# Output weights read from every fourth column of their rows instead of from 128 neighbouring ones

## The diff under test

The weights of the y product of bank `o` are the 128 columns o, o + 4, o + 8, ... of a row of `w_out`, where they were the columns 128 o to 128 o + 127. In float32 two neighbouring weight columns of a load then lie 16 bytes apart in the row of a partition, where they were 4 bytes apart. Bank `o` holds output feature 4 p + o on partition p, where it held 128 o + p. `A_block` loads rows 4 p + c of `w1` and `w2` on partition p, where it loaded rows 128 c + p, so that the second block multiplies the same pairs.

```diff
--- before.py
+++ after.py
@@ -309,7 +309,7 @@
         def A_block(half, kk, row, col):
 
             c = 2 * col + kk
-            return (moe2_w1, moe2_w2)[row].rearrange("k (s n) -> s k n", n=C)[half][c * P:(c + 1) * P, :]
+            return (moe2_w1, moe2_w2)[row].rearrange("(p c) (s n) -> s c p n", c=KM, n=C)[half, c]
 
         def W_block(kk, row, col):
 
@@ -984,7 +984,7 @@
                 for m in range(3):
                     pe.wait_ge(*((sq_hi, 1), (sq_hi, 1), (sq_split, 1))[m])
                     for o in range(KM):
-                        cols = slice(o * P, (o + 1) * P)
+                        cols = slice(o, C, KM)
                         w, moving = ((X_hi, v_hi), (X_lo, v_hi), (X_hi, v_lo))[m]
                         last = nc.tensor.matmul(ps_y[:, o, :], w[:, 0, cols], moving[:, 0, :], start=m == 0,
                                                 stop=False)
```

## What the kernel has to compute

```python
def reference(**kwargs):
    attn_out = _attn_ref(x, state)                  # 8 batches, 512 + 32 rows each, 8 heads x 64
    x = attn_out.transpose(0, 2, 1, 3).reshape(B * S, H * D)   # 4352 tokens x 512
    x = _moe_ref(x=x, **moe_kwargs)
    return _moe2_ref(x=x, **moe2_kwargs)

def _moe_ref(x, w_in, w_out):                       # w_in 512 x 2048, w_out 2048 x 512
    h = np.maximum(x @ w_in, 0.0)
    return (h * h @ w_out).astype(np.float32)

def _moe2_ref(x, w1, w2, w3, w_out):                # 512 x 1024 (w1, w2), 1024 x 1024, 1024 x 512
    a = x @ w1
    b = x @ w2
    h = a * b @ w3
    return (h @ w_out).astype(np.float32)
```

## Where the time went without the edit

| | |
|---|---|
| time before, median of 3 runs | 1179.85 us (1178.62 to 1180.55) |
| profiled execution, its time | 1178.21 us |
| its span in the trace | 1176.6 us |
| granted TensorE clock, mean of the span | 0.994 of 2.4 GHz |
| busy: PE / PE weight load / VectorE / ScalarE / GpSimd | 1157.5 / 961.9 / 750.7 / 517.4 / 103.4 us |
| DMA | 225.22 MB, mean 191 GB/s |

### One profiled run, no edit

How to read it: one execution, slowest core, us unless ns; L and a number is a source line. 1 busy time by engine, 2 the same in 40 slices (tenths; PEclk the granted TensorE clock), 3 DMA queues, 4 the chain that set the end, 5 groups by cost and what they waited for, 6 DMA issues and landing times.

```text
span 1176.6 us, 16359 instructions
## 1 busy us (share of the span) xinstructions
PE 1157.5 (98%) x6089; PEld 961.9 (82%) x6089; DVE 750.7 (64%) x1107; ACT 517.4 (44%) x896; POOL 103.4 (9%) x146
## 2 busy tenths in 40 slices
PE   9977999999999999999999999999999999999999
PEld 7865878878787887878888988888888888888888
DVE  6874758476675847667544656784577568654562
ACT  6773645454454545445444422262236224522242
POOL 0001122021121202112000000000000000000000
PEclk9998999999999999999999999999999999999999
DMA  9698784542627354263221358456845684665454
GB/s 340 222 344 253 217 286 127 182 159 86 227 85 245 89 182 157 87 217 115 82 71 41 131 212 308 177 191 264 309 161 200 250 300 155 230 222 197 161 210 166
DMA packets 66397, 225.22 MB, mean 191 GB/s; under 512 B 6816, under 2 KB 10400, under 8 KB 58144
## 3 DMA queue, kind: packets, MB, share of 16 engines
q1 hardware_dynamic: 51184, 171.46, 41.1%
q0 software_dynamic: 15152, 52.96, 13.9%
HBM read 162.53 MB, written 61.87 MB: 191 GB/s over the span
## 4 chain that ended last, share of the span: by engine, by line
PE 97%; DMA 2%; issue 1%; SPq 0%; ACT 0%; DVE 0%; ACTq 0%
PE ps_y L856 55%; PE ps_h L856 28%; PE ps_t L856 10%; PE ps_t L879 1%; PE ps_t L903 1%; DMA raw<-g_scratch 1%; DMA g_scratch<-v_raw 1%; PE ps_y L933 1%; PE ps_t L893 1%; PE ps_y L948 0%; PE ps_h L933 0%; PE ps_t L933 0%; DMA raw<-in_w_T 0%; SPq L593 0%; SPq L622 0%
## 5 line engine op out<-in xcount | busy, mean ns | idle before, releaser
L856 PE MATMUL ps_y<-v_hi,X_hi 128*128 128x512 f32 (+1 forms) x572 | 217.9, 381 | 0.0
L856 PE MATMUL ps_y<-v_lo,X_hi 128*128 128x512 f32 (+1 forms) x572 | 215.7, 377 | 0.0
L856 PE MATMUL ps_y<-v_hi,X_lo 128*128 128x512 f32 (+1 forms) x572 | 215.6, 377 | 0.0
L1515 DVE TENSOR_TENSOR t<-t 128x512 f32<-128x512 f32 (+1 forms) x144 | 95.2, 661 | 150.7 <-ACT t L1312 150.6
L1312 ACT ACTIVATE t<-ps_h 128x512 f32<-128x512 f32 (+1 forms) x144 | 82.6, 574 | 194.6 <-PE ps_h L856 193.8
L856 PE MATMUL ps_y<-X_hi,s_odd 128*128 128x512 f32 x448 | 140.7, 389 | 0.0
L1216 ACT CAST v_hi<-t 128x512 fp32r<-128x512 f32 (+1 forms) x144 | 86.2, 599 | 101.5 <-DVE t L1515 101.5
L1515 DVE TENSOR_TENSOR v_lo<-t,v_hi 128x512 fp32r<-128x512 f32 (+1 forms) x144 | 95.5, 663 | 52.1 <-ACT v_hi L1216 40.2
L856 PEld LDWEIGHTS ps_y<-v_hi,X_hi 128*128 128x128 f32 x572 | 107.4, 188 | 25.9 <-issue 6.1
L856 PEld LDWEIGHTS ps_y<-v_hi,X_lo 128*128 128x128 f32 x572 | 107.4, 188 | 20.0
L856 PEld LDWEIGHTS ps_y<-v_lo,X_hi 128*128 128x128 f32 x572 | 107.4, 188 | 19.1
(11 more groups left out here) (272 smaller groups left out, 2090.9 us busy)
## 6 DMA issues: line engine op xcount, KB each, us to landing
top<-s_scratch SPq DMA_DIRECT2D x16, 1792.0 KB, 7.3
s_odd<-s_scratch SPq DMA_DIRECT2D x16, 1792.0 KB, 7.3
GA<-w_scratch SPq DMA_DIRECT2D x19, 1024.0 KB, 5.2
raw<-g_scratch SPq DMA_DIRECT2D x64, 256.0 KB
GB<-w_scratch SPq DMA_DIRECT2D x9, 1024.0 KB, 6.4
x_f<-in_x_T SPq DMA_DIRECT2D x32, 256.0 KB, 4.2
raw<-in_moe_w_in SPq DMA_DIRECT2D x32, 256.0 KB
x_t<-in_x_tok SPq DMA_DIRECT2D x8, 1024.0 KB, 8.3
```

The lines of the kernel that those rows point to most:

```text
L856: mm = nc.tensor.matmul(dst, w, m, start=first and n == 0, stop=last and n == 2, skip_group_check=onto)
L1515: return nc.vector.tensor_tensor(dst, a, b, op)
```

## On the chip

Slower: a run takes 3.2% more time than it did.

The changed kernel took 1217.51 us (median of 3 runs, 1217.09 to 1218.26) against 1179.85 us before: a ratio of 1.032, 95% interval 1.030 to 1.034, or 37.7 us more. The span in the trace is 1216.6 us, 40.0 us longer, with the same number of instructions in the same order on every engine, the same DMA packets and the same mean granted clock, 0.994.

A forecast was written before the change was run, and what follows sets the result against it. The prediction took TensorE's y products to bound the kernel; its terms summed to 0 us, 1,180 us, plus 1 us for the 192 narrow products, giving 1,181 us, range 1,177 to 1,200.

The forecast's parts named there:

- TensorE bounds the kernel there: Where the change acts, the chain of waits is the y products for 55% of the span, starting every 0.23 us without gap.
- No instruction more, and the loads into the w1 and w2 blocks add 0: The change removes no instruction; four loads into the w1/w2 blocks keep 2 KB runs and take other rows: 0 us.
- A load's record of 0.19 us is mostly latency, and a load occupies its path for at most 0.12 us: Weight loads of y products: narrow products start 0.12 us apart beside 0.19 us records, so adjacent columns occupy at most 0.12 us.
- The 1,536 wide products stay at their pitch if the spacing adds less than 0.11 us: y products of 512 columns: the load stays under the 0.23 us product before it, if spacing adds under 0.11 us.
- 1 us for the 192 narrow products: y products of 256 columns in the state block: 1 us put on top of the 1,180 us sum.
- The strongest other side, a doubled load, 1,218 us: Load occupancy doubles to 0.24 us: about 23 us in state block, 15 us elsewhere, about 1,218 us; slower overall 0.30.

## Review

### Why the prediction was wrong

**The main cause.** The change makes TensorE read the y weights with every column alone in its 16 bytes. With the reordered rows of w1 and w2 alone the kernel took 1179.4 us against 1179.1; so all of the 37.7 us is the spaced weight load. It has two prices, 22 us in the state block, whose products stream 256 columns each (narrow ones), and 16 us in the eight batches, whose products stream 512 (wide ones).

**First price, 22 us: the load becomes the limit of the narrow products.** Its record grew from 0.188 to 0.310 us or more. In the state block, where the stationary weights change after each 256 streamed columns, products then started 233.1 ns apart in place of 117.9: 192 x 115.2 ns = 22.1 us. With only these 192 loads spaced the kernel took 1201.2 us, 22.1 us over its kernel before. That distance follows the load and not the 256 columns that are streamed: with every third column the record was 0.251 us and the distance 174.3 ns, with every second 0.193 us and 120.0 ns. With every third column half of the columns stand alone in their 16 bytes, and half of the extra was paid, 56.4 of 115.2 ns. So two columns in the same 16 bytes are loaded at almost full rate, and a load of columns that stand alone takes at least twice as long. Eight columns apart gave 239.6 ns, so distance beyond that hardly matters. The Trainium skill, SBUF — State Buffer, in its section on the DMA port swizzle, states 16-byte lines with full bandwidth when each is hit at least twice, and a penalty for each access that goes to a new line; the runs agree for the load (193 ns with two hits to a line, 310 with one). The same passage puts the free stride for float32 at 4 elements; here a stride of 4 paid the whole penalty and a stride of 2 made the load hardly longer, and the measurement decides.

**Second price, about 16 us: the batches, where wide products follow each other more slowly.** The change cost 16.3 us in the eight batches (1217.5 us against 1201.2 with the state block alone spaced). Their y products went from 227.0 to 235.0 ns and their h products, whose loads did not change, from 226.8 to 229.4. In the traces the batches grew by 17.4 us; 12.3 us of it lie on y products and 2.0 us on h products. Another 2.6 us lie where a group of y products comes right behind attention products: there the second product waited for its load, and 21 distances grew by 125.6 ns each, as the load record did. The slower wide products are not the longer load alone: with every second column the load fitted under a narrow product of 120 ns and the wide y products still went to 232.8 ns, and that kernel took 11.3 us more. Nor is it a price for each load: with one load in three spaced, in the batches alone, 11.6 us were lost, and the h products between went to 231.0 ns. With every fourth column a load also takes longer than a wide product (233.1 ns against 227.0), and how much of the 8.0 ns is owed to that was not separated. That spaced loads slow the wide products is shown; by what path in the memory or in TensorE is open. The Trainium skill, TensorE: Matmul & The Clock Gate, "Step-by-step: what each phase is for", says that loading the next tile's weights doesn't steal read bandwidth from the running matmul; these runs do not say that bandwidth is what is lost, but loads of nearly the same length (193 ns against 188), read with a stride of two columns, did put wide y products 5.8 ns further apart.

Point by point:

- *TensorE bounds the kernel there.* Right. Of the busy times only those of products and weight loads moved by more than 1 us, and the end moved with them.
- *No instruction more, and the loads into the w1 and w2 blocks add 0.* Right: 1179.4 us with that part alone, and the wait for one of them 3.4 us in place of 3.2. (They are 16, issued four at a time, and not four.)
- *A load's record of 0.19 us is mostly latency, and a load occupies its path for at most 0.12 us.* The bound is right: read from narrow products 118 ns apart, it is what made the doubled distance readable afterwards. "Mostly" is not borne out. In the state block the spaced records were 88 to 98 ns longer than the distance of the loads (262 against 174, 330 against 233, 338 against 240), and if that part is the same for neighbouring columns, it is about half of their 188 ns, an estimate.
- *The 1,536 wide products stay at their pitch if the spacing adds less than 0.11 us.* Wrong. With every second column the spacing added 2 ns to the distance of narrow products, and the wide ones still moved by 5.8 ns. The step took the load to be a thing that either fits under a product or doesn't, and left out that it could slow what streams beside it, and that behind attention products the load is not hidden at all. In the change that was 12.3 us on y products, 2.0 us on h products and 2.6 us behind attention products, where the sum had 0.
- *1 us for the 192 narrow products.* This step failed most: 22.1 us. The trace had no spaced load, and the sum set its price near zero without a reason from it, although no slack was known for these products: their distance was itself the upper bound on the load. The term left unpriced was the largest of the result.
- *The strongest other side, a doubled load, 1,218 us.* This came true in time, given 0.30 for slower and left outside the range, which ended at 1,200. Its 23 us for the state block was right in mechanism and size. Its 15 us for the batches was near in size, in part by luck: it had only that a load of 0.24 us is longer than a product of 0.23, at most 6.1 of the 8.0 ns measured. By that reasoning the third-column load, 0.174 us, should have left the wide y products alone; they went to 234.1 ns.

### What to carry to other kernels

Keep at least two float32 weight columns of a load in the same 16 bytes, and neighbours where one can; put a permutation of features where weights are fetched, as the w1 and w2 rows were reordered here at no cost (for the columns of w_out that was not tried). Before a change makes weight loads longer, look for the narrowest products that use them: the same spaced load cost 115 ns under 256 streamed columns and 8 ns under 512. And a load that still fits under its product is not free for that: loads of every second column, 5 ns longer in their record, cost this kernel 11 us.

### What the runs showed of the hardware that was not expected

- What a weight load of 128 fp32r columns takes goes by the spacing. Read from the distance of narrow products: 118 to 120 ns for neighbours or every second column, 174 for every third, 233 for every fourth, 240 for every eighth. The first is an upper bound, since the product itself streams 256 columns in that time.
- A spaced load slows wide products after it as well as beside it. With one load in three spaced (every fourth column), the six h products between, with loads of 188 ns, took 231.0 ns each on average, 4.2 more than before, and with all three spaced 229.4. With every second column in all three, only the first and the last of the six were slower (230.8 and 230.0 ns), the four between them stayed at 226.7. What carries this over is not known.
